# Block-diagonal queries from the host, a spread-out first block and a new order of loads in a fused attention, SiLU-MLP and routed-experts kernel

## The chip, the cores and the metric

The kernel runs on one core of one Trainium2 chip. The metric is the device time of one execution in microseconds, the median of several runs; lower is better.

## The reference, cut to what matters

Three layers follow one another over 3072 tokens of 512 channels.

```python
# attention: chunks of 32 queries see 16 keys to the left, 8 to the right and 8 memory keys
for c in range(nc):
    k_full = np.concatenate([mem_k, k_ctx], axis=2)
    v_full = np.concatenate([mem_v, v_ctx], axis=2)
    scores = scale * np.matmul(q_c, k_full.transpose(0, 1, 3, 2))
    scores = scores - np.max(scores, axis=-1, keepdims=True)
    a = np.exp(scores)
    a = a / (np.sum(a, axis=-1, keepdims=True) + 1e-09)
    out[:, :, c_start:c_end] = np.matmul(a, v_full)
...
# feed-forward, 512 -> 2048 -> 512
h = x @ w_in
g = h * (1.0 / (1.0 + np.exp(-h)))
x = g @ w_out
...
# eight experts, each token goes to one
logits = x @ w_gate + modality_bias[modality_id]
e_idx = np.argmax(logits, axis=1)
h = np.maximum(x[mask] @ w1[e], 0.0)
out[mask] = gate_w[mask, None] * (h @ w2[e])
```

## The kernel before

The program is written out by hand for each engine; semaphores order them, and each engine runs its list in order. The 3072 tokens are eight blocks of 384. A block has four pairs of heads, each with 12 chunks of 32 queries and 64 keys. `start()` does the attention of block 0 alone. After that `step(it)` runs 16 slots `f`; in it TensorE does the feed-forward layer of block it-1 (`first_product`, 12 matmuls a slot; `second_product`, 9 a slot, two slots later) and, in between, the attention of block it and, from it = 2, the routing of block it-2. The steps 3 to 6 are a hardware loop. The experts come last.

Every float32 operand of a large product is split in two: ScalarE rounds it (`w_hi`, `x_hi`, `g_hi`), and GpSimd or VectorE takes the rest (`w_lo`, `x_lo`, `g_lo`). The weights of the feed-forward layer are 32 pieces in eight loads (`load_first(0)` to `load_first(7)`, 1 MB each); ScalarE's `round_first` and GpSimd's `rest_of_first` make 8 of the pieces in `start()` and the others in the slots of step 1, GpSimd always ahead of the `g_lo` of the slot. `AT_START` says how many are made in `start()`.

A pair of heads takes these steps. The loads `load_q`, `load_k` and `load_v` are issued by SyncE, whose one list also holds the weight loads. ScalarE copies q into the two diagonal halves of `q_bd` (`spread_q`, two copies), so that one matmul serves both heads. TensorE does `scores`, VectorE subtracts the maximum (`softmax_in`), ScalarE takes the exponential (`softmax_exp`), VectorE normalises (`softmax_out`), TensorE transposes (`transpose_p`), ScalarE copies (`move_pt`), TensorE multiplies by v (`values`), ScalarE and VectorE split the result (`move_x`, `rest_of_x`). In a step the scores of pair 0 stand in slot 0 (in step 1: at the end of `start()`), those of pairs 1, 2 and 3 ahead of the first product of slots 2, 5 and 8. q lands in `q_in` and is spread from there, so the buffer for the load is free while `q_bd` is in use; k has two buffers, v one. In block 0 pairs 1 and 3 borrow parts of `wg_rows` and a second bank.

The routing lists the tokens by expert: GpSimd writes 128 single indices to their places in memory with an indirect DMA, once in slot 14 and twice in slot 15 (`list_tokens`), from step 2 on. Since GpSimd first has to do the `g_lo` of the slot, the last two fall into slot 0 of the next step.

Of the kernel before, what the change touches and what calls it, by code (L numbers as in the profile page):

```python
# [15 lines left out]
F32 = mybir.dt.float32  # L16
# [6 lines left out]
P = 128  # L23
# [18 lines left out]
AT_START = 8  # L42
# [29 lines left out]
SOFT = 7  # L72
ROUTE = 17

# [8 lines left out]
def program(nc, q_t, k_ctx, v_ctx, ids, w_in, w_out, w_gate, w_gate_t, bias, w1, w2, out):  # L83
# [4 lines left out]
    with ctx:  # L88
# [36 lines left out]
        q_in = early("q_in", [P, BLOCK])  # L125
        k_in = early("k_in", [P, 2, CHUNKS * KEYS])
        v_in = early("v_in", [P, CHUNKS * HEAD_DIM])
        q_bd = early("q_bd", [P, CHUNKS, 2 * CHUNK])
# [3 lines left out]
        x_lo = early("x_lo", [P, 2, KC, BLOCK], F32R)  # L132
        g_raw = early("g_raw", [P, 2, BLOCK])
# [57 lines left out]
        q_loaded, k_loaded, v_loaded = ([sem(f"{x}_loaded{i}") for i in range(2)] for x in "qkv")  # L191
# [9 lines left out]
        q_ready = sem("q_ready")  # L201
# [62 lines left out]
        def start_pieces(p):  # L264

            return range(p * AT_START // PAIRS, (p + 1) * AT_START // PAIRS)

        def doubled(it, p):

            return isinstance(it, int) and it == 0 and p % 2 == 1  # L270

        def scores_of(it, p):
            return (h_bank[0] if doubled(it, p) else s_bank)[:, 0:BLOCK]

        def prob_of(it, p):
            return wg_rows[:, 1, 0:BLOCK] if doubled(it, p) else prob[:, :]

        def q_of(it, p):
            return wg_rows[:, 0, 0:BLOCK] if doubled(it, p) else q_in[:, :]

        def v_of(it, p):
            return wg_rows[:, 2:4, :].rearrange("p e n -> p (e n)")[:, 0:CHUNKS * HEAD_DIM] if doubled(it, p) else v_in[:, :]

        def pairs_before(blk, p):

            if not isinstance(blk, int):
                return blk * PAIRS + p
            return blk * PAIRS + p - (1 if blk * PAIRS + p <= PAIRS else 0)
# [58 lines left out]
        def _(eng):  # L347


            def load_q(blk, p):  # L350
                need(eng, q_ready, pairs_before(blk, p) * 2)
                eng.dma_start(q_of(blk, p), row_of(q_t, blk, p)).then_inc(q_loaded[p % 2], 16)

            def load_k(blk, p):
                need(eng, scores_done, blk * PAIRS + p - 1)
                eng.dma_start(k_in[:, p % 2, :], row_of(k_ctx, blk, p)).then_inc(k_loaded[p % 2], 16)  # L356

            def load_v(blk, p):
                need(eng, pv_done, pairs_before(blk, p))
                eng.dma_start(v_of(blk, p), row_of(v_ctx, blk, p)).then_inc(v_loaded[p % 2], 16)  # L360
# [20 lines left out]
            load_q(0, 0)  # L381
            load_k(0, 0)
            load_v(0, 0)
            load_q(0, 1)
            load_k(0, 1)
            load_first(0)
            load_v(0, 1)
            load_q(0, 2)
            load_k(0, 2)
            load_first(1)  # L390
            load_q(0, 3)
            load_k(0, 3)
            load_v(0, 2)
            load_q(1, 0)
            load_k(1, 0)
            load_v(0, 3)
            load_first(2)
            load_first(3)

# [13 lines left out]
            for c in range(PAIRS, 2 * CHUNKS_W):  # L413
                load_first(c)
            load_ahead(1, 0)
# [53 lines left out]
        def _(eng):  # L469
# [4 lines left out]
            eng.memset(q_bd[:, :, :], 0.0).then_inc(pool_step, 1)  # L474
            eng.memset(prob_bd[:, :, :, :], 0.0).then_inc(pool_step, 1)
            eng.memset(ones[:, :], 1.0).then_inc(consts_made, 1)
            eng.wait_ge(pool_step, 4)
# [18 lines left out]
            eng.wait_ge(pool_step, 5)  # L496
# [66 lines left out]
            def start():  # L563
                for p in range(PAIRS):
                    rest_of_first(start_pieces(p))
# [65 lines left out]
        def _(eng):  # L631
# [7 lines left out]
            def spread_q(it, p):  # L639

                u = it * PAIRS + p
                eng.wait_ge(q_loaded[p % 2], it * (PAIRS * 8) + (p // 2 * 16 + 16))
# [911 lines left out]
```

## Time and profile before

| | us |
|---|---|
| median of three runs | 996.09 |
| lowest, highest | 995.0, 996.35 |
| span of the profiled execution | 998.9 |
| TensorE busy in it | 948.2 |

The profiled execution has no time of its own beside its span. The span is 2.8 us (0.28%) above the median. Times in the trace are counted from the start of the span. PE is TensorE's matmuls, DVE VectorE, ACT ScalarE, POOL GpSimd, SPq the list of SyncE.

### The profile page before, as it was taken

What the parts mean: (1) busy time and instruction counts of PE and PEld (TensorE: products, weight loads), DVE (VectorE), ACT (ScalarE), POOL (GpSimd) and SP (SyncE); (2) the same over time, 40 slices, a digit from 0 to 9 for tenths busy, and PEclk for the clock granted to TensorE, in tenths of its full rate; (3) what the DMA queues carried; (4) which work ended last, traced back from release to release, by engine and by line L of the source; (5) the groups of instructions that cost most, each with busy time, mean ns of one, the idle gap of its engine ahead of it and who ended that gap; (6) DMA issues with size and microseconds to landing.
All of it is one profiled execution on the core that took longest, in us unless ns stands there. A gap on an engine that the chain in (4) does not pass through costs nothing.

```text
span 998.9 us, 17777 instructions
## 1 busy us (share of the span) xinstructions
PE 948.2 (95%) x5896; PEld 815.5 (82%) x5897; DVE 471.6 (47%) x1117; ACT 330.0 (33%) x675; POOL 272.1 (27%) x285
## 2 busy tenths in 40 slices
PE   3599999999999999999999999999899999999993
PEld 3488888888888888888988888978788888888872
DVE  4333378368268258358448538645422422222221
ACT  4455343333343243343243323342322322222220
POOL 3267322222222222231232234230222222222211
PEclk9699999999999999999999999989999999999997
DMA  7921112342342142151241012232311111111101
GB/s 272 383 72 58 48 41 72 59 61 72 60 61 73 58 65 70 59 62 44 86 31 50 24 49 83 85 86 96 128 55 44 36 38 48 37 49 36 50 33 35
DMA packets 31426, 71.64 MB, mean 72 GB/s; under 512 B 5359, under 2 KB 9455, under 8 KB 31184
## 3 DMA queue, kind: packets, MB, share of 16 engines
q1 hardware_dynamic: 22208, 50.39, 19.3%
q0 software_dynamic: 5904, 13.57, 4.5%
q10 hardware_dynamic: 3200, 6.34, 1.9%
q8 instruction: 49, 0.80, 0.4%
q14 instruction: 65, 0.53, 0.2%
HBM read 57.53 MB, written 13.02 MB: 71 GB/s over the span
## 4 chain that ended last, share of the span: by engine, by line
PE 90%; DMA 3%; SPq 1%; issue 1%; ACT 1%; DVE 1%; POOL 0%; ACTq 0%; POOLq 0%; DVEq 0%
PE bank L1298 26%; PE bank L1284 26%; PE bank L1483 14%; PE bank L1355 13%; PE bank L1269 3%; PE bank L1245 2%; PE bank L1494 2%; DMA q_in<-q_t 2%; PE bank L1344 1%; PE bank L1255 1%; DMA token_lists<-token,slot 1%; SPq L374 0%; SPq L378 0%; PE bank L1320 0%; SPq L356 0%
## 5 line engine op out<-in xcount | busy, mean ns | idle before, releaser
L587 POOL TENSOR_TENSOR g_lo<-g_raw,g_hi 128x384 fp32r<-128x384 f32 x128 | 131.3, 1026 | 420.8 <-ACT g_hi L779 382.7
L742 ACT ACTIVATE g_raw<-bank 128x384 f32<-128x384 f32 x128 | 62.9, 491 | 361.5 <-PE bank L1284 351.0
L1284 PE MATMUL bank<-x_hi,w_hi 128*128 128x384 f32 x512 | 176.3, 344 | 0.0
L1284 PE MATMUL bank<-x_hi,w_lo 128*128 128x384 f32 x512 | 173.3, 338 | 0.0
L1284 PE MATMUL bank<-x_lo,w_hi 128*128 128x384 f32 x512 | 172.2, 336 | 0.0
L1298 PE MATMUL bank<-w_hi,g_hi 128*128 128x512 f32 x384 | 156.5, 408 | 2.2 <-POOL g_lo L587 2.2
L913 DVE SCALAR_TENSOR_TENSOR g_raw<-g_raw,bank 128x384 f32<-128x384 f32 x128 | 70.7, 552 | 186.2 <-ACT g_raw L742 184.5
L1298 PE MATMUL bank<-w_hi,g_lo 128*128 128x512 f32 x384 | 151.3, 394 | 0.0
L1298 PE MATMUL bank<-w_lo,g_hi 128*128 128x512 f32 x384 | 151.1, 393 | 0.0
L925 DVE CUSTOM_DVE_ANT_0 products<-y_sb,wg_rows 128x512 f32<-128x512 f32 x168 | 142.7, 849 | 4.5
L1284 PEld LDWEIGHTS bank<-x_hi,w_hi 128*128 128x128 f32 x512 | 96.6, 189 | 6.1
L1284 PEld LDWEIGHTS bank<-x_lo,w_hi 128*128 128x128 f32 x512 | 96.7, 189 | 4.2
L1284 PEld LDWEIGHTS bank<-x_hi,w_lo 128*128 128x128 f32 x512 | 96.4, 188 | 0.0
L1298 PEld LDWEIGHTS bank<-w_hi,g_hi 128*128 128x128 f32 x384 | 72.1, 188 | 16.5 <-POOL g_lo L587 2.9
L1298 PEld LDWEIGHTS bank<-w_hi,g_lo 128*128 128x128 f32 x384 | 72.0, 188 | 16.0
L1483 PE MATMUL bank<-w_hi,hid_hi 128*128 128x512 f32 x200 | 81.3, 407 | 2.7 <-DVE hid_lo L1075 1.5
L1355 PE MATMUL bank<-w_hi,xs_hi 128*128 128x512 f32 x200 | 81.9, 409 | 0.4 <-issue 0.4
L1298 PEld LDWEIGHTS bank<-w_lo,g_hi 128*128 128x128 f32 x384 | 72.2, 188 | 11.5
L1355 PE MATMUL bank<-w_lo,xs_hi 128*128 128x512 f32 x200 | 79.7, 398 | 0.0
L1355 PE MATMUL bank<-w_hi,xs_lo 128*128 128x512 f32 x200 | 79.6, 398 | 0.0
L1483 PE MATMUL bank<-w_lo,hid_hi 128*128 128x512 f32 x200 | 79.3, 396 | 0.0
L1483 PE MATMUL bank<-w_hi,hid_lo 128*128 128x512 f32 x200 | 79.2, 396 | 0.0
(169 smaller groups left out, 1191.5 us busy)
## 6 DMA issues: line engine op xcount, KB each, us to landing
k_in<-k_ctx SPq DMA_DIRECT2D x32, 384.0 KB, 4.6
v_in<-v_ctx SPq DMA_DIRECT2D x30, 384.0 KB, 3.2
w_raw<-w SPq DMA_DIRECT2D x8, 1024.0 KB, 5.5
token_rows<-y_sb ACTq DMA_DIRECT2D x8, 774.0 KB
q_in<-q_t SPq DMA_DIRECT2D x30, 192.0 KB, 3.6
w_raw<-w_in SPq DMA_DIRECT2D x4, 1024.0 KB, 9.1
w_raw<-w_out SPq DMA_DIRECT2D x4, 1024.0 KB, 10.3
wg_rows<-w_gate_t SPq DMA_DIRECT2D x1, 2048.0 KB, 15.2
```

Of the source, the lines that this page charges most:

```text
L587: eng.tensor_tensor(g_lo[:, f % 2, :], g_raw[:, f % 2, :], g_hi[:, f % 2, :].bitcast(F32), ALU.subtract).then_inc(g_split, 1)
L742: eng.activation(g_raw[:, f % 2, :], h_bank[f % 2][:, 0:BLOCK], ACT.Tanh, scale=0.5)\
L913: eng.scalar_tensor_tensor(out=g, in0=g, scalar=1.0, in1=h_bank[f % 2][:, 0:BLOCK], op0=ALU.add, op1=ALU.mult).then_inc(g_done, 1)
L925: ins = eng.tensor_tensor_reduce(products[:, :], y_sb[:, t, 0:D], wg_rows[:, e, :], 1.0, 0.0, ALU.mult, ALU.add, scored[:, t, e:e + 1])
L1245: mm = eng.matmul(scores_of(it, p)[lo:lo + KEYS, (c // 2) * KEYS:(c // 2 + 1) * KEYS], q_bd[:, c, :], k_in[:, p % 2, c * KEYS:(c + 1) * KE ...
L1255: tr = eng.transpose(pt_bank[:, a * P:(a + 1) * P], prob_of(it, p)[:, a * P:(a + 1) * P], ident[:, :])
L1269: mm = eng.matmul(dst, v_of(it, p)[:, g * HEAD_DIM:(g + 1) * HEAD_DIM], prob_bd[:, g, :, :].rearrange("p t s -> p (t s)"), start=True, sto ...
L1284: mm = eng.matmul(h_bank[f % 2][:, 0:BLOCK], a, b, start=(k == 0 and n == 0), stop=(k == KC - 1 and n == 2))
L1298: mm = eng.matmul(y_bank[t][:, :], a, b, start=(f == 0 and n == 0), stop=(f == FC - 1 and n == 2))
L1355: mm = eng.matmul(up_bank(j, n)[:, :], a, b, start=(k == 0 and m == 0), stop=(k == KC - 1 and m == 2))
L1483: mm = eng.matmul(y_bank[0][:, :], a, b, start=(f == 0 and m == 0), stop=(f == FE - 1 and m == 2))
L1494: tr = eng.transpose(b[:, f * P:(f + 1) * P], hid[:, n * 512 + f * P:n * 512 + (f + 1) * P], ident[:, :])
```

## The change

Four things change together.

- The host lays q out block-diagonally with zeros, 384 KB for a pair of heads and block where it was 192 KB. `load_q` writes straight into `q_bd`; `spread_q`, `q_in`, `q_ready` and the clearing of `q_bd` are gone. `q_bd` is one buffer, so a load of q waits for the scores of the pair before it (`scores_done`).
- In block 0 each of the four pairs has its own place for q, k, v and the probabilities and a bank of its own for the scores; the loads of block 0 wait for nothing. VectorE's halves of the softmax are interleaved (`OPENING`).
- Four instead of eight pieces of the weights are made in `start()`, and only after the copies of pair 2. In step 1 each k of a first product waits for its own piece.
- The loads stand in another order, and the last four weight loads come behind loads that wait for the scores.

```diff
-AT_START = 8
+AT_START = 4
...
+OPENING = (("in", 0), ("in", 1), ("out", 0), ("in", 2), ("out", 1), ("in", 3), ("rest", 0), ("out", 2), ("rest", 1),
+           ("out", 3), ("rest", 2), ("rest", 3))
...
         def q_of(it, p):
-            return wg_rows[:, 0, 0:BLOCK] if doubled(it, p) else q_in[:, :]
+            return (q_bd[:, :], lent(0), lent(1), lent_g[:, 0, :])[p] if opening(it) else q_bd[:, :]
...
             def load_q(blk, p):
-                need(eng, q_ready, pairs_before(blk, p) * 2)
-                eng.dma_start(q_of(blk, p), row_of(q_t, blk, p)).then_inc(q_loaded[p % 2], 16)
+                if not opening(blk):
+                    alone(eng, scores_done, blk * PAIRS + p - (PAIRS - 1 if isinstance(blk, int) and blk * PAIRS + p == PAIRS else 0))
+                eng.dma_start(q_of(blk, p), row_of(q_t, blk, p)).then_inc(q_loaded[p], 16)
...
-            with eng.Fori(1, BLOCKS - 1) as blk:
-                for p in range(1, PAIRS):
+            load_k(1, 3)
+            load_q(1, 3)
+            load_v(1, 2)
+            load_ahead(1, 3)
+            with eng.Fori(2, BLOCKS - 1) as blk:
+                for p in range(PAIRS):
                     load_ahead(blk, p)
-                load_ahead(blk + 1, 0)
+            load_ahead(BLOCKS - 1, 0)
...
             def start():
-                spread_q(0, 0)
-                spread_q(0, 1)
                 softmax_exp(0, 0)
-                spread_q(0, 2)
...
+                softmax_exp(0, 1)
+                move_pt(0)
+                softmax_exp(0, 2)
+                move_x(0, 0, 0)
+                move_pt(1)
+                softmax_exp(0, 3)
+                move_x(0, 1, 0)
+                move_pt(2)
+                round_first(range(AT_START // 2))
+                move_x(0, 2, 0)
+                move_pt(3)
+                round_first(range(AT_START // 2, AT_START))
+                move_x(0, 3, 0)
...
                     if attn and p < PAIRS and third == 0:
                         softmax_exp(it, p)
-                    if attn and p + 1 < PAIRS and third == 0:
-                        spread_q(it, p + 1)
-                    if ahead and f == FC - 3:
-                        spread_q(it + 1, 0)
...
                 for k in range(KC):
+                    if isinstance(it, int) and it == 1 and f % PER_CHUNK == 0:
+                        eng.wait_ge(lo_split, f // PER_CHUNK * 2 * PER_CHUNK + k + 1)
...
             def start():
                 scores(0, 0)
                 scores(0, 1)
...
+                scores(0, 2)
+                transpose_p(0, 0)
+                values(0, 0)
+                scores(0, 3)
+                transpose_p(0, 1)
+                values(0, 1)
+                transpose_p(0, 2)
+                values(0, 2)
+                transpose_p(0, 3)
+                scores(1, 0)
+                values(0, 3)
...
-                        if isinstance(it, int) and it == 1:
-
-                            eng.wait_ge(lo_split, (f // PER_CHUNK * 2 + 1) * PER_CHUNK)
```

How the rows of an engine stand before and after is shown at three places.

SyncE before, from its first load on: q, k and v of block 0, two of the eight weight loads between them, and waits on the spreading and on TensorE (`wg_rows` is the borrowed place of pair 1).

```order
L352 DMA q_in<-q_t 128x384
L356 DMA k_in<-k_ctx 128x768
L360 DMA v_in<-v_ctx 128x768
L352 DMA wg_rows<-q_t 128x384
L356 DMA k_in<-k_ctx 128x768
L378 DMA w_raw<-w_in 128x4x512
L360 DMA wg_rows<-v_ctx 128x768
L352 DMA q_in<-q_t 128x384 [waits q_ready]
L356 DMA k_in<-k_ctx 128x768 [waits scores_done]
L374 DMA w_raw<-w_out 128x4x512
L352 DMA wg_rows<-q_t 128x384 [waits q_ready]
L356 DMA k_in<-k_ctx 128x768 [waits scores_done]
```

SyncE after, from the fourth pair's q on (six loads of q and k and one of v stand ahead of these, none of which waits): the rest of block 0, then q, k, k and v of block 1 and the third and fourth weight load, then q of pair 1 of block 1.

```order
L367 DMA lent_g<-q_t 128x768
L372 DMA lent_g<-k_ctx 128x768
L377 DMA wg_rows<-v_ctx 128x768
L395 DMA w_raw<-w_in 128x4x512
L377 DMA wg_rows<-v_ctx 128x768
L377 DMA lent_g<-v_ctx 128x768
L391 DMA w_raw<-w_out 128x4x512
L367 DMA q_bd<-q_t 128x768 [waits scores_done]
L372 DMA k_in<-k_ctx 128x768 [waits scores_done] x2
L377 DMA v_in<-v_ctx 128x768 [waits pv_done]
L395 DMA w_raw<-w_in 128x4x512
L391 DMA w_raw<-w_out 128x4x512
```

All of block 0 is now asked for at once; the rows for q are twice as wide (768 for 384).

SyncE before, the start of its loop body, which serves pairs 1 to 3 of a block and pair 0 of the next: the first k is pair 2's and waits for the scores of pair 0; the first q is pair 2's and waits for the spreading of pair 1. The q of pair 1 came at the end of the body before, behind the spreading of pair 0.

```order
L356 ISA [waits scores_done]
L356 DMA k_in<-k_ctx 128x768
L227 ISA
L352 ISA [waits q_ready]
L352 DMA q_in<-q_t 128x384
L360 ISA [waits pv_done]
L360 DMA v_in<-v_ctx 128x768
```

SyncE after, the start of its loop body, which serves the four pairs of a block: the first k and the first q are pair 1's, then v of pair 0, then k of pair 2.

```order
L372 ISA [waits scores_done,consts_made]
L372 DMA k_in<-k_ctx 128x768
L238 REGISTER_ALU
L367 DMA q_bd<-q_t 128x768 [waits scores_done,consts_made]
L377 REGISTER_ALU [waits pv_done,consts_made]
L377 DMA v_in<-v_ctx 128x768
L372 ISA [waits scores_done,consts_made]
L372 DMA k_in<-k_ctx 128x768
```

The q of pair 1 now waits for the end of the scores of pair 0 of the same block, the event for which the k of pair 2 waited before and waits still.

GpSimd before and after, from the first pieces of the weights on (`w_lo` are pieces, `g_lo` the rests of slots 0, 1 and 2 of step 1).

```order
L560 TENSOR_TENSOR w_lo<-w_raw,w_hi 128x512 [waits hi_split] x9
L587 TENSOR_TENSOR g_lo<-g_raw,g_hi 128x384 [waits g_hi_done]
L560 TENSOR_TENSOR w_lo<-w_raw,w_hi 128x512 [waits hi_split] x2
L587 TENSOR_TENSOR g_lo<-g_raw,g_hi 128x384 [waits g_hi_done]
L560 TENSOR_TENSOR w_lo<-w_raw,w_hi 128x512 [waits hi_split] x2
```

```order
L584 TENSOR_TENSOR w_lo<-w_raw,w_hi 128x512 [waits hi_split] x6
L610 TENSOR_TENSOR g_lo<-g_raw,g_hi 128x384 [waits g_hi_done]
L584 TENSOR_TENSOR w_lo<-w_raw,w_hi 128x512 [waits hi_split] x2
L610 TENSOR_TENSOR g_lo<-g_raw,g_hi 128x384 [waits g_hi_done]
L584 TENSOR_TENSOR w_lo<-w_raw,w_hi 128x512 [waits hi_split] x2
```

Ahead of the `g_lo` of slot 2 stood 13 pieces and stand 10.

## Rows read from the trace of the kernel before

**Rows 1.** The page: the span, and busy time of the engines.

```profile
span 998.9 us, 17777 instructions
PE 948.2 (95%) x5896; PEld 815.5 (82%) x5897; DVE 471.6 (47%) x1117; ACT 330.0 (33%) x675; POOL 272.1 (27%) x285
```

**Rows 2.** TensorE's waits after 52 us: engine, line, releaser, total, times, longest.

```profile
PE bank L1298 <- POOL g_lo L587: 2.2, 2, 1.1
```

**Rows 3.** The chain that ended last, 0 to 50 us: start, duration, what.

```profile
5.89 7.01 DMA q_in<-q_t
...
34.94 11.21 DMA q_in<-q_t
```

**Rows 4.** The timeline of the opening, all engines: start, duration, engine, line, operation.

```profile
3.50 1.28 ACT L646 ACT_TABLE_LOAD   x1 [3.37 <-DMA q_in<-q_t]
...
7.66 0.07 DVE L880 MEMSET bank<- 64x16 f32 x1 [7.55 <-PE bank L1245]
...
9.50 0.55 DVE L894 TENSOR_REDUCE row_sum<-prob 128x6 f32<-128x384 f32 x1 [0.59 <-ACT prob L653]
...
10.52 0.56 DVE L900 TENSOR_TENSOR prob<-prob,row_sum 128x384 f32<-128x384 f32 x1
...
11.14 0.90 PE L1255 MATMUL bank<-ident,prob 128*128 128x128 f32 x3 [0.86 <-DVE prob L900]
...
14.01 0.99 ACT L665 ACTIVATE prob_bd<-bank 64x384 f32<-64x384 f32 x2
...
17.71 1.35 DVE L900 TENSOR_TENSOR wg_rows<-wg_rows,row_sum 128x384 f32<-128x384 f32 x1
...
36.76 0.69 PE L1284 MATMUL bank<-x_hi,w_hi 128*128 128x384 f32 x1
...
47.29 1.55 PE L1245 MATMUL bank<-k_in,q_bd 128*64 128x64 f32 x24 [5.81 <-ACT q_bd L646]
```

**Rows 5.** The timeline of GpSimd in step 1.

```profile
55.20 2.52 POOL L560 TENSOR_TENSOR w_lo<-w_raw,w_hi 128x512 fp32r<-128x512 f32 x2
59.80 1.02 POOL L587 TENSOR_TENSOR g_lo<-g_raw,g_hi 128x384 fp32r<-128x384 f32 x1 [2.07 <-PE bank L1298]
```

**Rows 6.** A stretch of the opening: busy time of each engine, clock, DMA share, GB/s.

```profile
12.00:14.00 2.00, 0.04 (x1) 0.00 (x0) 0.33 (x1) 1.04 (x2) 0.00 (x0) 1.00 1.05 406
```

**Rows 7.** Timeline around the start of step 3.

```profile
193.31 0.92 PE L1245 MATMUL bank<-k_in,q_bd 128*64 128x64 f32 x24
193.56 1.05 POOL L505 DMA_INDIRECT token_lists<-token,slot  x1 [0.17 <-issue]
195.06 0.33 SPq L356 DMA_DIRECT2D k_in<-k_ctx  x1
202.73 0.92 PE L1245 MATMUL bank<-k_in,q_bd 128*64 128x64 f32 x24
```

**Rows 8.** Loads of k issued at 117.30, 195.06, 272.23, 349.35, 427.03, 503.96: us to landing.

```profile
k_in<-k_ctx SPq DMA_DIRECT2D x1, 384.0 KB, 3.1
k_in<-k_ctx SPq DMA_DIRECT2D x1, 384.0 KB, 12.6
k_in<-k_ctx SPq DMA_DIRECT2D x1, 384.0 KB, 11.3
k_in<-k_ctx SPq DMA_DIRECT2D x1, 384.0 KB, 10.7
k_in<-k_ctx SPq DMA_DIRECT2D x1, 384.0 KB, 11.7
k_in<-k_ctx SPq DMA_DIRECT2D x1, 384.0 KB, 12.3
```

**Rows 9.** The load of q issued at 198.69.

```profile
q_in<-q_t SPq DMA_DIRECT2D x1, 192.0 KB, 9.6
```

**Rows 10.** The stretch from 195.06, columns as in rows 6.

```profile
195.06:206.50 11.44, 11.44 (x79) 10.11 (x78) 3.60 (x8) 5.21 (x11) 4.00 (x4) 1.00 0.85 26
```

**Rows 11.** A stretch in the wait ahead of 47.29, columns as in rows 6.

```profile
44.25:44.50 0.25, 0.00 (x0) 0.00 (x0) 0.00 (x0) 0.00 (x0) 0.00 (x0) 0.50 1.02 406
```

More of the change, by code:

```diff
@@ L73 @@
 ROUTE = 17
+OPENING = (("in", 0), ("in", 1), ("out", 0), ("in", 2), ("out", 1), ("in", 3), ("rest", 0), ("out", 2), ("rest", 1),
+           ("out", 3), ("rest", 2), ("rest", 3))
+SOFT_STEPS = {"in": (1, 2, 3), "out": (4, 5, 6, 7), "rest": ()}
+FIRST_SOFT = {at: n + 1 for n, at in enumerate((p, k) for what, p in OPENING for k in SOFT_STEPS[what])}
 COUNTS = [(1, 1), (0, 1), (3, 1), (2, 1), (6, 2), (5, 2), (4, 2), (3, 2)]
@@ L563, in start @@
             def start():
-                for p in range(PAIRS):
-                    rest_of_first(start_pieces(p))
+                rest_of_first(range(AT_START))
             def step(it, par, attn, ffn, route, ahead):
@@ L1024, in start @@
             def start():
-                for p in range(PAIRS):
-                    softmax_in(0, p, 0)
-                    softmax_out(0, p)
-                    if p > 0:
-                        rest_of_x(0, p - 1, 0)
-                rest_of_x(0, PAIRS - 1, 0)
+                for what, p in OPENING:
+                    if what == "in":
+                        softmax_in(0, p, 0)
+                    if what == "out":
+                        softmax_out(0, p)
+                    if what == "rest":
+                        rest_of_x(0, p, 0)
             def step(it, par, attn, ffn, route, ahead):
@@ L1238, in scores @@
                 u = it * PAIRS + p
[L1239 to L1242 removed]
+                eng.wait_ge(q_loaded[p], landed(it))
+                eng.wait_ge(k_loaded[p], landed(it))
+                if isinstance(it, int) and it == 1 and p == 0:
+                    eng.wait_ge(soft_step, soft_at(0, 0, 3))
+                elif not opening(it):
+                    eng.wait_ge(soft_step, u * SOFT - (SOFT - 3))
                 for c in range(CHUNKS):
                     lo = (c % 2) * KEYS
[L1245 to L1246 removed]
+                    mm = eng.matmul(scores_of(it, p)[lo:lo + KEYS, (c // 2) * KEYS:(c // 2 + 1) * KEYS],
+                                    q_of(it, p)[:, c * 2 * CHUNK:(c + 1) * 2 * CHUNK],
+                                    k_of(it, p)[:, c * KEYS:(c + 1) * KEYS], start=True, stop=True)
                 mm.then_inc(scores_done, 1)
@@ L1362, in start @@
                 scores(0, 1)
-                for p in range(PAIRS):
-                    transpose_p(0, p)
-                    if p + 2 < PAIRS:
-                        scores(0, p + 2)
-                    if p == PAIRS - 1:
-                        scores(1, 0)
-                    values(0, p)
+                scores(0, 2)
[9 more added lines that the diff above has]
+                values(0, 3)
             def step(it, par, attn, ffn, route, ahead):
@@ L1532, in with_memory, with on_diagonal @@
         return split_heads(np.stack(chunks, axis=2)).reshape(BATCH, PAIRS, 2, 2, CHUNKS, KEYS, HEAD_DIM)
+    def on_diagonal(a):
+        spread = np.zeros((*a.shape[:-1], CHUNKS, 2, CHUNK), a.dtype)
+        for h in range(2):
+            spread[:, :, :, h, :, :, h, :] = a[:, :, :, h].reshape(*a.shape[:3], HEAD_DIM, CHUNKS, CHUNK)
+        return spread
     q = split_heads(inputs["q"]).reshape(BATCH, PAIRS, 2, 2, BLOCK, HEAD_DIM)
```

143 lines of the change are left out of this document (68 added, 75 removed).

## The prediction

> **What bounds the kernel now.** The page comes first: TensorE is busy 948.2 of 998.9 us [rows 1], so what is left is where it waits. The list of its waits shows where that is not: after 52 us its largest wait on another engine adds up to 2.2 us [rows 2]. Whatever frees ScalarE or VectorE after that gains nothing, and whatever makes TensorE wait there is lost in full. The chain that ended last shows where it is: up to 47 us it runs through two landings of q, one of 7.01 us and one of 11.21 [rows 3]. The timeline of the opening gives the prices: the first product starts at 36.76, and at 47.29, ahead of slot 2 of step 1, TensorE comes out of a wait of 5.8 us for the second of these q [rows 4]. The change works on these first 50 us and on SyncE's loads in every step after them, so those loads I looked up one by one.
>
> **The opening.** Prices: scores 1.55 us; first half of the softmax with the exponential 1.84 (7.66 to 9.50), of which VectorE 1.26; second half 1.58 (9.50 to 11.08); three transposes 0.90, the two copies 0.99 [rows 4]; values like scores, 1.5. Before, the second half often ran beside GpSimd's pieces of the weights: its last operation took 1.35 instead of 0.56 [rows 4], and one before it likewise. Now the pieces come later, so I use 1.58 for all four pairs.
>
> The loads: with the queue full it moves 406 GB/s [rows 6]. q and k of pair 0 are 0.79 MB now. At the lower rate of the first few us (about 300) I put them at 5.9, the time of the first scores before. Behind them k of pair 1 lands at about 8.2, k of pair 2 at 10.6, k of pair 3 at 13.7, the first weights at 17.3, q and k of block 1 at 23.9, each by bytes ahead over this rate plus 1.5 us. That 1.5 is how much later than its bytes the q with the 7.01 us landed.
>
> The chain then: scores of pair 0 end 7.5, of pair 1 9.8; first halves end 8.7 and 11.05; second half of pair 0 ends 12.6; transposes 13.55; copies 14.6; values 16.1; scores of pair 3 17.5; its first half 18.8; second half of pair 2 20.9 and of pair 3 23.5; copies of pair 2 22.9, values 24.4; transposes of pair 3 25.1, copies 26.1; scores of block 1 26.5; values of pair 3 27.8. GpSimd ends the fourth piece at 29.3, ScalarE having rounded it behind the copies of pair 3 (1.26 a piece [rows 5]). So the first product starts at 27.7 for 36.76 and ends near 30.3 for 39.4: **9.1 us earlier**.
>
> Next, q of pair 1 of block 1. SyncE issues it when the scores of block 1 end (26.5), behind 10.5 MB, which at this rate are moved by 30.7, so it lands at 32.2 to 33. TensorE is there at 32.4. The wait of 5.8 shrinks to some 0.6: **5.2 us**. With it goes the slow stretch behind it: the granted clock had fallen to 0.50, its level of 1.2 GHz, at 44.25, 2.8 us after TensorE stopped [rows 11], and the scores then took 1.55 where they take 0.92 at full clock [rows 4, 7]; with the product behind them that is **1.7 us**. Between 9.1 alone and all three, I take all three.
>
> Against it, GpSimd has four pieces more to make in step 1, always ahead of the slot's g_lo. Slot 4 needs pieces 9 to 12. Before, all 12 were made by slot 2; now the last two come in slot 3, behind the g_lo of slot 2. That g_lo waits for ScalarE's tanh of slot 3, so the pieces end about 5.5 us after the first product of slot 3 (0.5 tanh, 0.5 exponential, 0.5 move_x, 0.5 g_hi, then 1.02 and 2.52 [rows 5]). TensorE has 3.0 us of other work and 1.6 for the first three k: a wait of **1.1**, and 0.3 in slot 12 by the same count. Bounds: nothing, if ScalarE is ahead; 2.5, one pair of pieces, at both slots if it is behind. The single waits per k cost nothing; TensorE passes such waits in slot 0 already. Sum of the opening: 9.1 + 5.2 + 1.7 - 1.4 = **14.6 us gained**.
>
> ScalarE's table load moves from the spread of q to the first exponential. It took 1.28 and the next instruction followed at once [rows 4]; VectorE is busy with pair 1 meanwhile, so it is hidden, as exp ends at 10.6 and VectorE is free at 11.05. The Trainium skill, ScalarE: Activation LUTs, What ACT_TABLE_LOAD costs, adds a drain of about 1.38 us behind each load. By it the exponential would end at 12.0 and the opening gain 1.0 less; the row shows no drain here.
>
> **The loads in the steps.** q has one buffer now, and q of pair 1 is asked for when the scores of pair 0 are done and needed by the scores of pair 1. In step 3 these stand at 193.31 (0.92 long) and 202.73: 8.50 us between end and need [rows 7]; the four pairs of such rows of steps 4 to 7 give the same to 0.01. Before, q went to a buffer of its own and this load stood before the scores of pair 0. What does a load issued at that moment take? The k of pair 2 answers it: it waited for the same event, was 384 KB like q now, and was first in the queue. In step 2 it landed after 3.1 us, in steps 3 to 7 after 12.6, 11.3, 10.7, 11.7 and 12.3 [rows 8]. Nobody waited for it, as it was needed three slots later. What differs is the listing of tokens: its first indirect write goes out at 193.56, the k at 195.06 [rows 7], the other two writes at 200.38 and 201.69, and from 195.06 to 206.5 the DMA engines are 0.85 busy at 26 GB/s [rows 10] where they can do 406. The k was issued 0.83, 0.75, 0.38, 0.77 and 0.60 us after the scores' row ends. With q in its place TensorE waits delay + landing - 8.50: 4.9 + 3.6 + 2.6 + 4.0 + 4.4 = **19.4 us lost**. The second and third write are issued ahead of the wait, so the wait doesn't move them. In steps 1 and 2 there is no listing and nothing is lost.
>
> TensorE idles in these waits. One stop in the opening let the clock fall after 2.8 us [rows 11] and cost 1.85 us on coming back (0.63 for the scores, 1.15 for the product). Four of the five waits are longer. Bounds 0 and 5 x 1.85; I take 3.5 times: **6.5 us lost**. The softmax, v and k of pair 2 behind q move with TensorE and have slots to spare.
>
> ScalarE loses 7 blocks of spreads (4 x 1.06 us), where nothing waits for it [rows 2]: nothing. The extra 6 MB of q lie on engines mostly idle: nothing, apart from the above.
>
> Sum: -14.6 + 19.4 + 6.5 = +11.3 on 998.9, so 1010.2; the profiled execution is 2.8 above the median of the runs, so 1007.
>
> **The rivals.**
> *Half the price.* q lands like the small q issued at 198.69, after 9.6 us [rows 9]: a wait of about 1.9 five times and no fall of the clock. -14.6 + 9.7 = -4.9: 991. For it: that load crossed the same listing. Against: it was issued 3.6 us later and landed with the k, not before.
> *No price.* The listing doesn't hold q up, and the opening alone decides: 981.5. It takes over as soon as q lands within 7.7 us of its issue. For it speaks only the load of step 2; five rows stand against it. The rule behind it is in the Trainium skill, DMA: Bandwidth & Descriptors, Queues, rings and completion order: each DMA engine takes turns between its queues packet by packet. By it 128 tiny writes would cost a load only its share. The 12.6 us of rows 8 speak against so small a share.
> *The opening is bound by DMA.* q doubles its bytes. If q of pair 1 of block 1 lands as late after TensorE gets there as before, the 5.2 and 1.7 are gone: -7.7 + 25.9 = +18.2, 1014. For it: the full rate must hold for 25 us on end. Against: fewer bytes stand ahead of this q than before, when all eight weight loads did.
>
> **How the numbers follow.** Within 0.2%, or 2 us, a measurement of this kernel tells nothing from no change. Full price 0.60, at 1007 (own range 1001 to 1012: clock term 0 to 9, opening 13 to 17); DMA-bound opening 0.10, at 1014; half price 0.13, at 991; no price 0.12, at 981.5; between half and full 0.05, of which 0.03 within 2 us. So faster 0.25, same 0.03, slower 0.72. The range 986 to 1014 leaves out the no-price case and half of the DMA-bound one.
>
> **What would show it.** Right: the first product of step 1 starts near 28; TensorE waits 2.5 to 5 us on DMA into q_bd ahead of the scores of pair 1 in steps 3 to 7, not in 2; the granted clock falls to 0.50 in most of them; a short wait on w_lo in slot 4. Wrong: those loads land in under 8 us, or the first product starts after 31.

## The result and the profile after

| | before | after |
|---|---|---|
| median, us (runs) | 995.88 (4) | 989.83 (4) |
| lowest, highest | 995.0, 996.35 | 989.18, 992.55 |
| ratio, 95% interval | 1 | 0.9938 [0.9927, 0.995] |
| profiled span | 998.9 | 988.5 |

The change made the kernel 0.6% faster, where 1007 us had been forecast, with 0.72 for slower. The two spans differ by more than the runs do: with the kernel after, a run's time is its span + 1.6, so the execution behind [rows 1] took about 1000.5 by this estimate and was a dear one of its kernel. Of the 10.4 us between the spans, 4.9 stand at the start of step 7 and 5.5 behind it. A second execution of the kernel before (`before_again`, below) reaches step 7 at the same 502.44 and ends at 994.4: what made the first one dear in time lies behind step 7, 2.6 us of it in two waits that the second doesn't have, the first of them on the gather of the experts' rows:

```profile
PE bank L1344 <- DMA xs<-token_rows,list_id: 1.5, 1, 1.5
PE bank L1483 <- DVE w_lo L847: 1.1, 1, 1.1
```

The page of the kernel after, as [rows 1]:

```profile
span 988.5 us, 17671 instructions
PE 947.0 (96%) x5896; PEld 813.9 (82%) x5897; DVE 468.9 (47%) x1117; ACT 296.5 (30%) x611; POOL 272.8 (28%) x284
```

TensorE's waits after 30 us (engine, line, releaser, total, times, longest):

```profile
PE bank L1259 <- DMA q_bd<-q_t: 6.1, 4, 2.4
PE bank L1304 <- POOL w_lo L584: 1.6, 3, 0.8
PE bank L1504 <- DVE hid_lo L1086: 1.4, 1, 1.4
PE bank L1318 <- POOL g_lo L610: 1.4, 2, 1.1
```

Both new waits of the prediction are there, on q and on pieces of the weights. That on q is much smaller than its 19.4 us.

TensorE in the opening and the start of step 1: the start of the first product, its fourth k, the scores of pair 1, the first second product, the fourth k of slot 4.

```profile
27.35 0.44 PE L1304 MATMUL bank<-x_hi,w_hi 128*128 128x384 f32 x1
29.76 0.44 PE L1304 MATMUL bank<-x_hi,w_hi 128*128 128x384 f32 x1 [0.44 <-POOL w_lo L584]
33.20 0.92 PE L1259 MATMUL bank<-k_in,q_bd 128*64 128x64 f32 x24 [0.57 <-DMA q_bd<-q_t]
36.51 0.48 PE L1318 MATMUL bank<-w_hi,g_hi 128*128 128x512 f32 x1
46.77 0.44 PE L1304 MATMUL bank<-x_hi,w_hi 128*128 128x384 f32 x1 [0.75 <-POOL w_lo L584]
```

Against [rows 4], the first product starts 9.4 us sooner and these scores 14.1. The scores of pair 0 of step 3 start at 179.63 for 193.31 [rows 7]: 13.7 us gained, with nothing lost yet. At the start of step 7 (497.54 for 502.44) 4.9 are left. So 8.8 us go between steps 3 and 6. In step 4 that looks so (SPq's row is the request for q of pair 1):

```profile
256.89 0.92 PE L1259 MATMUL bank<-k_in,q_bd 128*64 128x64 f32 x24
257.05 0.98 POOL L529 DMA_INDIRECT token_lists<-token,slot  x1 [0.15 <-PE bank L1318]
257.95 0.33 SPq L367 DMA_DIRECT2D q_bd<-q_t  x1
268.40 1.47 PE L1259 MATMUL bank<-k_in,q_bd 128*64 128x64 f32 x24 [2.02 <-DMA q_bd<-q_t]
```

The same stretch by windows (columns as in [rows 6]): the DMA engines are 0.85 busy at 33 GB/s. At 268 the full rate is back, but by then TensorE has stood still, and in the next stretch its granted clock is 0.50, its level of 1.2 GHz.

```profile
261.00:266.00 5.00, 5.00 (x27) 4.42 (x25) 2.92 (x6) 1.03 (x3) 2.98 (x3) 1.00 0.85 33
...
268.00:269.00 1.00, 0.60 (x13) 0.61 (x14) 0.00 (x0) 0.40 (x1) 0.52 (x1) 0.77 1.05 420
269.00:270.00 1.00, 1.00 (x18) 0.88 (x16) 0.00 (x0) 0.00 (x0) 0.47 (x1) 0.50 0.54 189
```

The landings of q of pair 1, asked for at 103.58 (step 2), 180.70, 257.95, 339.24, 417.50 and 498.50 (steps 3 to 7), as [rows 8]:

```profile
q_bd<-q_t SPq DMA_DIRECT2D x1, 384.0 KB, 3.0
q_bd<-q_t SPq DMA_DIRECT2D x1, 384.0 KB, 8.3
q_bd<-q_t SPq DMA_DIRECT2D x1, 384.0 KB, 10.3
q_bd<-q_t SPq DMA_DIRECT2D x1, 384.0 KB, 9.4
q_bd<-q_t SPq DMA_DIRECT2D x1, 384.0 KB, 10.7
q_bd<-q_t SPq DMA_DIRECT2D x1, 384.0 KB, 8.2
```

### The profile page after: what moved, and what is told of

It is laid out like the page before. It is cut to its first block, busy times and chain, and to the rows that moved or that the text cites. A ratio compares the mean times of both kernels' runs of the same rounds, so it can differ in the third digit from the quotient of the medians.

```text
span 988.5 us, 17671 instructions
## 1 busy us (share of the span) xinstructions
PE 947.0 (96%) x5896; PEld 813.9 (82%) x5897; DVE 468.9 (47%) x1117; ACT 296.5 (30%) x611; POOL 272.8 (28%) x284
## 4 chain that ended last, share of the span: by engine, by line
PE 90%; DMA 4%; POOL 1%; issue 1%; DVE 1%; ACT 1%; POOLq 0%; SPq 0%; ACTq 0%; DVEq 0%
PE bank L1318 25%; PE bank L1304 25%; PE bank L1504 14%; PE bank L1375 14%; DMA q_bd<-q_t 4%; PE bank L1259 3%; PE bank L1287 3%; PE bank L1515 2%; PE bank L1364 1%; PE bank L1270 1%; DMA k_in<-k_ctx 1%; POOL g_lo L610 0%; POOL w_lo L584 0%; ACT prob_bd L677 0%; PE bank L1340 0%
## 5 line engine op out<-in xcount | busy, mean ns | idle before, releaser
L1318 PEld LDWEIGHTS bank<-w_hi,g_hi 128*128 128x128 f32 x384 | 72.2, 188 | 15.7 <-POOL g_lo L610 2.4
L1318 PEld LDWEIGHTS bank<-w_lo,g_hi 128*128 128x128 f32 x384 | 72.3, 188 | 11.4
## 6 DMA issues: line engine op xcount, KB each, us to landing
w_raw<-w_out SPq DMA_DIRECT2D x4, 1024.0 KB, 12.2
```

What stands on the lines that cost most here:

```text
L1318: mm = eng.matmul(y_bank[t][:, :], a, b, start=(f == 0 and n == 0), stop=(f == FC - 1 and n == 2))
```

## The experiments

They ran in five groups on four chips, called A (group 1), B (2 and 3), C (4) and D (5). On which chip the result and the first profile were taken isn't known; it can be one of these. Ratios are against the kernel before in the same group, whose medians were 1003.27, 998.01, 996.93, 997.92 and 996.8. Below, the *end* of a load is its landing counted from the start of the scores of pair 0 of its step; it is worked out from landings that are read to 0.1 us and is good to that. TensorE needs q 9.42 to 9.49 us behind that start.

### The change again, and whether the writes are the cause

The changed kernel unchanged:

> The changed kernel once more, unchanged, for a second trace and more times. Both theories: about 990 us, 6 us below the kernel before. If the waits on q ahead of the scores of pair 1 belong to the kernel and not to one execution, they come again in steps 4, 5 and 6, 1 to 2.5 us each, and not in steps 3 and 7.

All three writes of a listing moved away from the load, into slot 3 of the next step (for the listings of steps 2 to 6):

```diff
-                    if route and f == FC - 2:
+                    late = not isinstance(it, int) or it == 2
+                    if isinstance(it, int) and it == 2 and f == FC - 2:
+                        eng.wait_ge(lists_cleared, 16)
+                    if (not isinstance(it, int) or it == BLOCKS - 1) and f == 3:
+                        for t in range(TT):
+                            list_tokens(it - 1, t)
+                    if route and f == FC - 2 and not late:
                         list_tokens(it, 0)
-                    if route and f == FC - 1:
+                    if route and f == FC - 1 and not late:
                         list_tokens(it, 1)
                         list_tokens(it, 2)
```

> The changed kernel with the three indirect writes of the token lists of steps 2 to 6 moved from slots 14 and 15 into slot 3 of the next step, behind the scores of pair 1. Theory A (the indirect writes hold up the load of q): q of pair 1 lands 3 to 4 us after its issue in every step, the waits on q (5.5 us) and the slow clock behind two of them (about 3.5 us) are gone, and the time falls by about 9 us, to 981. Theory B (the single buffer and three loads asked for at once make q late, whatever the listing): the waits stay and the time is 990.

The same edit in the kernel before:

> The kernel before with the same move of the indirect writes. Theory A: the k of pair 2, which took 10.7 to 12.6 us in steps 3 to 7, lands in 3 to 4 us. Theory B: it takes as long as before. Both: the time stays at 996, since nobody waited for this k.

Only the first write moved (`for t in (0,)`):

> The changed kernel with only the first indirect write of each list moved to slot 3 of the next step; the second and third stay 6 and 7.3 us behind the start of the scores of pair 0. If the first write starts the slow stretch, q has landed before the second is issued: 3 to 5 us, no waits, 981. If the last write alone decides when q lands, the landings stay at 9 to 11 us and the time at 990.

| chip A | median | ratio | landings of q, steps 3 to 7 |
|---|---|---|---|
| changed, again | 1005.54 | 1.0046 [1.0022, 1.0071] | 9.5, 12.2, 11.5, 12.2, 9.6 |
| writes moved | 988.48 | 0.9867 [0.9835, 0.9898] | 3.1, 3.0, 3.2, 3.2, 3.1 |
| before, writes moved | 1003.6 | 1.0012 [0.9989, 1.0035] | (k) 3.1, 3.1, 3.0, 3.0, 3.1 |
| first write moved | 989.29 | 0.9867 [0.9822, 0.9911] | 2.9, 3.1, 3.1, 3.1, 3.0 |

TensorE's waits with the changed kernel on this chip, and its row of scores in step 4:

```profile
PE bank L1259 <- DMA q_bd<-q_t: 13.9, 6, 3.9
...
271.61 1.55 PE L1259 MATMUL bank<-k_in,q_bd 128*64 128x64 f32 x24 [3.94 <-DMA q_bd<-q_t]
```

Three things follow. The writes delay the load, and what that costs is the wait on q with the clock behind it: without them the landing is 3 us, the waits of steps 3 to 7 are gone, and the time falls by 17 us. In the kernel before the k lands after 3 us too (10.7 to 12.6 on [rows 8]; the unchanged kernel has no trace on this chip), and the time does not move, since nobody waits for that k. And on this chip the same changed kernel is slower than before, with waits on q of 13.9 us, 0.55 of it in the opening. They stand in steps 3 and 7 too (1.16 and 1.08), where the first expectation had none. Against the forecast this is nearer, but not there: 13.3 us of wait in steps 3 to 7 for 19.4, and 0.5% lost for 1.1%.

The moved writes still delay what is asked for beside them. In slot 3 they meet the q of pair 3, asked for 0.9 us behind the first of them, which then lands after 8.4, 9.2 and 12.1 us in steps 4 to 6; TensorE needs it only in slot 8 and doesn't wait. In step 3 (0.9 us behind) and step 7 (0.3 us behind) it lands after 3.1 and 3.2 us all the same; why is open.

### Which write, and what the load's place in the queue does

> The changed kernel, unchanged, as the measure for the three others of this group. On the chip of the result it took 0.994 of the kernel before, on a second chip 1.005. In both, the opening gained 13.7 us in the profile, and what differed was how late q of pair 1 landed in steps 3 to 7 (8.2 to 10.7 us against 9.5 to 12.2). Both theories expect a ratio between these two here; if the landings are near 9, the ratio is near 0.994, if they are near 11.5, near 1.005.

The second and third write moved, the first left (`for t in (1, 2)`):

> The first write of each token listing stays where it is, 0.3 us behind the start of the scores; the second and third go to slot 3 of the next step. Theory A1, each write makes a slow stretch of its own that goes on for some 5 us: q is in flight only with the first, lands after 5 to 7 us, ahead of its need 8.5 us after the end of the scores, there is no wait on q in steps 3 to 7, and the time is that with all three moved, 0.987 of the kernel before. Theory A2, the first write alone opens a slow stretch of 11 us or more and the other two only lie in it: q lands as late as with all three, 9 to 12 us, and the time is that of the changed kernel of this group.

SyncE asks for the k of pair 2 ahead of q:

```diff
-                if p < PAIRS - 1:
-                    load_k(blk, p + 1)
+                if p == 0:
+                    load_k(blk, 1)
+                    load_k(blk, 2)
+                    load_q(blk, 1)
+                elif p < PAIRS - 1:
+                    if p > 1:
+                        load_k(blk, p + 1)
                     load_q(blk, p + 1)
```

> SyncE asks for the k of pair 2 ahead of the q of pair 1, so 384 KB more stand ahead of this q in its queue; the writes stay. If a fixed time after the writes ends the slow stretch and the loads then move at full rate, this costs q about 1 us (384 KB at 400 GB/s), five times: 5 us more than the changed kernel, and 1 or 2 falls of the clock, together 5 to 9 us. If the slow stretch is a low rate by bytes (26 GB/s on average in the trace of before), q lands several us later in each step, over 13 us, and the kernel loses 15 us or more.

| chip B | median | ratio | ends of q, steps 3 to 7 |
|---|---|---|---|
| changed | 991.6 | 0.9932 [0.991, 0.9954] | 9.3, 11.4, 11.1, 11.9, 9.4 |
| last two moved | 991.49 | 0.994 [0.9917, 0.9963] | 9.6, 12.1, 10.6, 11.6, 9.2 |
| k ahead of q | 1008.43 | 1.0099 [1.0078, 1.012] | 13.0, 13.3, 12.0, 13.8, 12.7 |

The first write alone makes the whole delay of q of pair 1 (theory A2); that all three moved gained no more than the first alone says the same. The two later ones delay the next load instead: q of pair 2, asked for 10.4 to 13.2 us behind the start of the scores, lands after 8.4 to 10.6 us in the changed kernel and after 3.1 to 5.5 us without them. TensorE waits for it in neither. With k ahead, step 4, the requests at 264.74 and 265.24:

```profile
k_in<-k_ctx SPq DMA_DIRECT2D x1, 384.0 KB, 11.0
q_bd<-q_t SPq DMA_DIRECT2D x1, 384.0 KB, 11.6
```

The k in front ends where q did (9.6, 12.2, 11.1, 12.0, 9.4; to 0.8 us), and the q behind it 0.9 to 3.4 us later. So k and q cost the same in the same place. The 17 us lost match the second expectation, the landings (11.3, 11.6, 10.4, 12.1 and 11.4) neither: q isn't over 13 us, but its ends move by 3.7, 1.9, 1.0, 1.9 and 3.4, and all of that is wait (18.4 us on q for 6.9) with more falls of the clock behind it. In steps 4 to 6 a load's bytes in front cost 1.0 to 1.9 us, in steps 3 and 7 over 3: neither a fixed end of the slow stretch nor a low rate by bytes explains both, and no run here shows which steps differ in what.

### How late q is asked for, and how long the write is

> The changed kernel, unchanged, as the measure for the three others of this group. By what the three executions read so far gave: q of pair 1 lands 8 to 12 us after its issue in steps 3 to 7, and the ratio to the kernel before is 0.993 to 1.005.

q is asked for only when VectorE has the maximum of pair 0:

```diff
                     load_k(blk, p + 1)
+                    if p == 0:
+                        alone(eng, soft_step, soft_at(blk, 0, 2))
                     load_q(blk, p + 1)
```

> SyncE asks for q of pair 1 only when VectorE has the maximum of pair 0, about 0.7 us later, as late as the k of pair 2 was asked for before; nothing else is in front of it. Theory C, the load's price depends on how many of its bytes are moved before the slow stretch begins, and the prediction erred because q goes out 0.7 us sooner than that k: the landing grows by 1 to 3 us (to 10.7 to 12.6 where the control has 8 to 11), so the wait grows by 1.7 to 3.7 in each of the steps 3 to 7, 8 to 18 us in all with the falls of the clock. Theory D, the end of the slow stretch is set by the write alone and the load ends with it: the landing shrinks by the 0.7 us, the waits stay, and the time is that of the control within 2 us.

The first write cut to 64 indices, with a full one in slot 3 of the next step. Two of the edit's lines are shown. The second and third write stay in slot 15, where the expectation can be read as moving them too:

```diff
...
+                rows = slice(0, P if half else 64)
+                eng.indirect_dma_start(out=lists, out_offset=bass.IndirectOffsetOnAxis(ap=slot[rows, 0, :], axis=0),
...
```

> The first write of each listing is cut to its first 64 of 128 indices; a write of all 128 follows in slot 3 of the next step, with the second and third. Theory E, the slow stretch lasts as long as the write has indices left: the first write lands in 4.5 us instead of 8.5 to 9, q 4 to 6 us after its issue, no wait in steps 3 to 7, and the time is that with all writes moved, 0.987 of the kernel before. Theory F, the length is a fixed latency: q lands as late as in the control, and so does the time.

| chip B | median | ratio | ends of q, steps 3 to 7 | landings of the first write |
|---|---|---|---|---|
| changed | 992.19 | 0.9948 [0.9932, 0.9963] | 9.9, 11.5, 11.0, 12.1, 9.4 | 9.4, 8.7, 7.9, 8.9, 9.1 |
| q asked for later | 1002.62 | 1.0063 [1.0042, 1.0085] | 12.8, 11.6, 11.4, 12.1, 12.2 | |
| half a write | 999.63 | 1.0024 [1.0012, 1.0036] | 8.5, 10.0, 8.1, 8.6, 8.7 | 5.1, 6.4, 4.8, 5.0, 6.0 |

The delay of 0.7 to 1.1 us changes nothing in steps 4 to 6 (within 0.4 us, as theory D has it: the load ends with the slow stretch) and costs 3.0 and 2.8 us in steps 3 and 7 (theory C). Neither holds alone. Half the indices take 2.3 to 4.3 us off the write's landing and 0.7 to 3.5 off q's. That speaks against theory F, a fixed latency. Theory E's 4 to 6 us for q aren't reached, it takes 7.0 to 8.9; the second write goes out 5.8 to 6.0 us behind the start of the scores, while q is still in flight, and no run moved it away beside a short first one. The scores of step 7 start at 489.90 for 499.14. The time is worse all the same, by a wait that the edit itself brings. The full write has to wait for the short one; in step 7, where both stand together, GpSimd is held by it and its g_lo is late:

```profile
567.45 0.92 POOL L541 DMA_INDIRECT token_lists<-token,slot  x1 [0.15 <-issue]
572.14 0.99 POOL L541 DMA_INDIRECT token_lists<-token,slot  x1 [3.77 <-DMA token_lists<-token,slot]
573.15 1.01 POOL L623 TENSOR_TENSOR g_lo<-g_raw,g_hi 128x384 fp32r<-128x384 f32 x1
```

```profile
PE bank L1337 <- POOL g_lo L623: 7.9, 4, 4.7
```

That is 6.5 us more than the 1.4 of the changed kernel. Behind the start of step 7 this run needs 14.1 us more than the changed kernel of its group; 2.0 more are a wait on the gather of the experts' rows, and the rest was not resolved.

### The interleaving of the softmax

```diff
-OPENING = (("in", 0), ("in", 1), ("out", 0), ("in", 2), ("out", 1), ("in", 3), ("rest", 0), ("out", 2), ("rest", 1),
+OPENING = (("in", 0), ("out", 0), ("in", 1), ("out", 1), ("in", 2), ("rest", 0), ("out", 2), ("in", 3), ("rest", 1),
```

> VectorE takes the second half of each pair's softmax in turn, in 0, out 0, in 1, out 1, in 2, out 2, in 3, out 3, instead of interleaved; loads and places as in the changed kernel. If the interleaving is what brings the first product forward, it starts some 1.5 to 3 us later than in the control (each half waits for ScalarE's exponential, 0.6 us a pair, and the first values come sooner); if the loads and the places do it, it starts within 0.5 us, and the time is that of the control.

993.77 us, ratio 0.9962 [0.9945, 0.9979], beside the changed kernel's 0.9948 [0.9932, 0.9963]: no difference that can be told. The first product starts no later than in the changed kernel of the group (27.99 for 28.75). The first values come 1.2 us sooner than in the changed kernel of the group (14.62 for 15.81), the scores of pair 1 of block 1 0.4 later (33.96 for 33.57). So it isn't the interleaving that brings the opening forward. What is left are the places, the banks and the loads; no run takes them apart. The number of pieces isn't it: with eight in the start (below) the first product starts at 28.00.

### Why the row of k was dearer than q

> The changed kernel, unchanged, as the measure for this group: by the other executions 0.993 to 1.005 of the kernel before, q of pair 1 landing after 8 to 12 us in steps 3 to 7.

q asked for as in the changed kernel, the v and k behind it only at 4.9 us (`alone(eng, soft_step, soft_at(blk, 0, 4))` behind the load of q):

> q of pair 1 goes out at the same moment as in the changed kernel (1.06 us behind the start of the scores), but the v and the k that stood 0.6 and 1.15 us behind it go out only at 4.9 us, when VectorE has the row sums. Theory G, the loads behind it in the queue help q or do nothing: it lands as in the changed kernel (8.4 to 11.0 us), or later by 1 us or more if they helped. Theory H, they hold it up: it lands 1 us or more sooner. Time: that of the changed kernel on this chip within 2 us if nothing changes, 5 us more per us of landing otherwise.

Both, q later and nothing behind it:

> Both: q asked for at 1.9 us and nothing behind it until 4.9 us, which is how the k of pair 2 stood in the kernel before (1.75 us, next load at 5.4). That k ended 14.35, 13.05, 12.45, 13.45 and 14.05 us behind the start of the scores; q with the delay alone ended at 12.84, 11.64, 11.36, 12.05 and 12.19. If the loads behind it make up the rest, q ends near the k of before, each wait is 1 to 2 us longer than with the delay alone, and the time is 6 to 9 us over that run's 1.006 of the kernel before; if not, it ends as with the delay alone, at about 1.006.

| chip C | median | ratio | ends of q, steps 3 to 7 |
|---|---|---|---|
| changed | 993.38 | 0.9955 [0.9941, 0.997] | 9.4, 11.9, 10.7, 11.7, 9.7 |
| q alone | 992.26 | 0.9945 [0.9923, 0.9967] | 9.6, 12.2, 10.6, 10.9, 9.3 |
| q late and alone | 1002.7 | 1.0054 [1.0037, 1.0071] | 12.4, 12.0, 10.9, 12.4, 12.4 |

The loads behind q neither help nor hurt it by more than 0.8 us (theory H falls). What was left was the row itself. (The expectation quoted the ends of that k with the same 1.75 us for each step; with each row's own request they are 14.35, 12.97, 12.00, 13.39 and 13.82.)

> The kernel before, unchanged, for a second reading of the row on which the prediction's largest term rests. Theory I, the row is a property of that kernel: the k of pair 2 ends 12.5 to 14.4 us behind the start of the scores again (landings of 10.7 to 12.6 us). Theory J, the execution that was read was a dear one: it ends 11 to 12.5 us behind it, like q when q was delayed, landings of 9 to 10.7 us. Time: 1.000.

> The kernel before with its second and third write moved to slot 3 of the next step, the first left where it is. In the kernel before these two go out 7.1 and 8.4 us behind the start of the scores, 1.1 us later than in the changed kernel, and the k of pair 2 is still in flight. Theory K, these two make up the rest by which that k is later than the delayed q: its landing falls by 1 us or more against the unchanged kernel of this group. Theory L, the first write alone sets it, as it did in the changed kernel: the landing is the same within 0.5 us. Time: 1.000 by both, as nobody waits for this k.

997.55 us, 1.0013 [0.9998, 1.0027], and 996.7 us, 1.0001 [0.9986, 1.0015]. The kernel before, unchanged, around the start of step 3, to be laid beside [rows 7], and its five landings of that k, beside [rows 8]:

```profile
193.23 0.92 PE L1245 MATMUL bank<-k_in,q_bd 128*64 128x64 f32 x24
193.48 1.05 POOL L505 DMA_INDIRECT token_lists<-token,slot  x1 [0.17 <-issue]
194.34 0.33 SPq L356 DMA_DIRECT2D k_in<-k_ctx  x1
```

```profile
k_in<-k_ctx SPq DMA_DIRECT2D x1, 384.0 KB, 8.2
k_in<-k_ctx SPq DMA_DIRECT2D x1, 384.0 KB, 10.5
k_in<-k_ctx SPq DMA_DIRECT2D x1, 384.0 KB, 9.2
k_in<-k_ctx SPq DMA_DIRECT2D x1, 384.0 KB, 10.2
k_in<-k_ctx SPq DMA_DIRECT2D x1, 384.0 KB, 8.4
```

This decides between I and J. Nothing in the kernel differs, and the k is asked for 1.11 us behind the start of the scores where it was 1.75, and lands after 8.2 us where it was 12.6. Theory J stands, more strongly than expected: these five are q's five landings in the changed kernel (8.3, 10.3, 9.4, 10.7, 8.2) to 0.5 us. With the two later writes taken away the ends are 9.5, 11.6, 10.5, 12.0 and 9.5, for 9.3, 11.6, 10.3, 11.3 and 9.4. Nothing falls by 1 us, so theory K is out; L's 0.5 us hold but for the 0.7 of step 6.

Whether it is the chip or the execution that makes the rows dear, this pair alone doesn't show. The changed kernel was traced twice on chip B, with landings of q of 8.2, 10.3, 10.0, 10.8, 8.4 and 8.8, 10.4, 9.9, 11.0, 8.4 us, and on chip C and in the result with 8.2 to 10.8; only on chip A they are 1.2 to 2.1 us longer than the result's.

### The fastest version

The writes moved, and `AT_START` 6, or 8:

> All three writes moved to slot 3 of the next step, as in the run at 0.987, and six instead of four pieces of the weights made in the start. The wait of slot 4 of step 1 on a piece (0.7 to 1.6 us in the traces) should go, and the first product should start no later, as ScalarE rounds the two more behind the copies of pair 3: 1 us faster than with the writes moved alone, 0.986. If the two more pieces hold up the first product by GpSimd (1.26 us a piece), it is 1 to 2 us slower than that: 0.988 to 0.989.

> The fastest version so far (writes moved, six pieces in the start: 0.983) with eight pieces in the start, as many as the kernel before made. The wait of slot 4 is gone with six already. If GpSimd's two pieces more lie ahead of the first rest that the first product needs, the first second product starts up to 2.5 us later and the time is 0.984 to 0.986; if they fit, it is 0.983.

With six, on chip B: 980.84 us, 0.9829 [0.9811, 0.9848]. With eight, on chip C: 981.76 us, 0.9835 [0.981, 0.9859]. TensorE's largest waits after 30 us with six:

```profile
PE bank L1510 <- DVE hid_lo L1092: 1.4, 1, 1.4
PE bank L1324 <- POOL g_lo L610: 1.4, 2, 1.1
PE bank L1521 <- ACT hid L813: 1.1, 1, 1.1
PE bank L1265 <- DMA q_bd<-q_t: 0.8, 1, 0.8
```

The wait on pieces is gone, as is that on q in steps 3 to 7. Step 2 starts at 100.83; with four pieces, on chip A, it was 102.31. Six and eight can't be told apart, and that six are faster than four (0.9867 on chip A) isn't shown by these intervals either.

## Why the prediction was wrong

**What bounds the kernel: right.** Whatever made TensorE wait in the steps was lost. The moved writes show it from both sides: 17 us in the changed kernel, nothing in the one before, by the same edit.

**The opening: right, 13.7 us for 14.6.** The first product starts at 27.35 (forecast 27.7); the wait for q of pair 1 of block 1 is 0.57 (0.6); from its scores to the first second product it takes 3.31 us where it took 4.97, 1.7 less, as forecast for the clock. There 15.7 us are gained, and the pieces take 2.1 of them back, for a forecast of 1.4: 1.4 in slot 4 (1.1) and 0.7 in slot 12 (0.3). The list of waits shows only 0.75 and 0.40 of it. From the first product of slot 4 to the second product behind it, before and after:

```profile
59.64 0.33 PE L1284 MATMUL bank<-x_hi,w_hi 128*128 128x384 f32 x1
61.74 0.39 PE L1298 MATMUL bank<-w_hi,g_hi 128*128 128x512 f32 x1
```

```profile
43.90 0.33 PE L1304 MATMUL bank<-x_hi,w_hi 128*128 128x384 f32 x1
47.40 0.39 PE L1318 MATMUL bank<-w_hi,g_hi 128*128 128x512 f32 x1
```

It takes 3.50 us for 2.10. The waits per k, put at nothing, cost 0.44 in the very first product. That the table load is hidden is right too: it stands at 8.11, the exponential follows at 9.40 and ends at 9.92, and VectorE, waiting for the scores of pair 1, goes on at 10.25. The opening bound by DMA did not come.

**The wait on q in steps 3 to 7: right as a mechanism, 3.5 times too large; this is the step that failed.** The term was "delay + landing - 8.50", 19.4 us in all. The measured waits are about 0, 2.02, 1.10, 2.41 and 0: 5.5. The formula holds: put in the rows of the second execution of the kernel before (request 0.19 us behind the row of the scores, 0.04 in step 7, landings 8.2, 10.5, 9.2, 10.2, 8.4) and it gives 0, 2.2, 0.9, 1.9 and 0, 5.0 us in all. What was mis-sized is the input, taken as a property of the kernel from five rows of one execution: on [rows 8] the k lands after 10.7 to 12.6 us, and the same k, same kernel, elsewhere after 8.2 to 10.5. Three hints were there. The execution's span lay above the median of the runs; its excess stands behind step 7 and not in these landings, but in the trace of the changed kernel from chip A a dear end (496.3 us behind the start of step 7) and late landings come together as well. In step 3 [rows 7] the request stood 1.75 us behind the start of the scores, of which only 0.92 was the scores' row. And the wait was a difference of two numbers near 10: delay and landing together came out 23% smaller, and with them the wait 71%.

**The clock: right kind, half the size.** Forecast were 3.5 falls, 6.5 us. In steps 3 to 6 8.8 us were lost, of which 5.5 are waits on q; the 3.3 left go with two falls, behind the waits of 2.02 and 2.41 us (scores of 1.47 and 1.06 instead of 0.92): from these scores to the start of the next step it takes 1.7 and 1.5 us longer than in the kernel before, in step 5 no longer. That is 1.6 a fall for the 1.85 of the forecast. That the number of falls follows from the waits agrees with chip A, where waits of 3.9, 3.2 and 3.9 us in steps 4 to 6 are followed by three falls, 5.5 us in all by the same count.

**The sum.** -13.7 + 5.5 + 3.3 = -4.9, which is what the start of step 7 shows. The runs moved by 6.1; what lies behind the start of step 7 varies by more than the 1.2 between them (496.5 and 491.9 us in the two executions of the kernel before).

**The rivals.** The outcome is what the half-price rival, 991, gave as a time, in part by luck: its 9.7 us were five waits and no fall, and what came is 5.5 us in three waits and 3.3 in two falls. No price, 981.5 or 0.985 of before, is near what the moved writes do: 0.9867. Its rule, that each DMA engine takes turns between its queues packet by packet, is from the Trainium skill, DMA: Bandwidth & Descriptors, Queues, rings and completion order. The landings of q, 3 us without the write and 8 to 12 with it, say that turns between queues are not all that a load meets here. The same page of the Trainium skill says under Back-pressure in remote DMA that writes which stall hold up the engine's other queues as well. It says so of transfers between cores; the stretch at 0.85 busy and 33 GB/s is what this would look like, and no run here showed that it is the reason.

**How far the price depends on the chip.** On A the changed kernel is at 1.0046 [1.0022, 1.0071], in the result and on B and C at 0.993 to 0.996. So even the direction that was forecast is right on A, but the 1.011 isn't reached there either. What makes the landings 1.2 to 2.1 us longer on A, and 0.8 to 4.4 us longer in the first execution of the kernel before than in the second, stays open: the code, the order of the requests and the writes were the same.

## What to carry to other kernels

A wait that is the difference of a landing and a slack is priced from more than one execution, and from more than one chip, or its forecast spans the landings that others may show; five similar rows of one trace are one sample. Before a load with no slack is put behind a small scattered write, look at what large loads take while such a write is in flight. If they take three times as long, move the write to where nothing waits for a load: here the changed kernel gained 1.7% by it on chip A (988.48 for 1005.54), more than the change itself brought anywhere.

## What the runs showed of the hardware that was not expected

- An indirect write of 128 single indices to memory lands after 7.5 to 10.2 us when it is the first of its listing, and the load of 384 KB asked for 0.8 to 2.6 us behind it after 8.0 to 12.6 us instead of 3. With 64 indices the write takes 4.8 to 6.4 us and the load 7.0 to 8.9. A load asked for 4.9 us ahead of such a write (first write moved: 2.9 to 3.1 us) had landed before it went out.
- Each such write delays the loads beside it: with the second and third write in place q of pair 2 took 8.4 to 10.6 us, with them moved 3.1 to 5.5, and then it was q of pair 3, beside the moved writes, that took 7.4 to 10.6 in steps 3 to 6. Not every such load is delayed: with all three moved, q of pair 3 took 3.1 us in step 3, asked for 0.9 us behind a write.
- The same load in the same kernel lands after 8.2 us in one execution and 12.6 in another. On chip A, where the changed kernel's landings of q were 1.2 to 2.1 us longer than in the result, the change had the other sign.
- In step 4 of the changed kernel a wait of 2.0 us was followed by a fall of the granted clock to 0.50; in step 5 one of 1.1 us was not.
